# Last tiles and cumulative sums of two heads in one transfer each, and nine early transfers asked for by ScalarE

## What was changed

The 64-row last tiles of Q, K and V of the two heads of a pair come in one transfer instead of two, and so do both heads' rows of cum_bc and of cum_tail; the semaphore counts waited for are lowered to suit. The bytes are the same. A pair's Q, K and V so take three issues each instead of four, and cum_bc and cum_tail one each instead of two. ScalarE, in place of SyncE, issues the Q rows of pair 1 (right behind those of pair 0) and the V rows of pairs 0 and 1 (behind its two copies into cum_tail).

```diff
--- before.py
+++ after.py
@@ -799,32 +799,29 @@
         block = ctx.enter_context(nc.Block())
+        def load_v(eng, p):
+            dst, loaded, pair = v_f[p % 2], v_loaded[p % 2], slice(2 * p, 2 * p + 2)
+            for hh in range(2):
+                eng.dma_start(dst[:, hh, 0:FULL, :], vf[2 * p + hh, 0:FULL * P, :].rearrange("(t r) d -> r t d", r=P)).then_inc(loaded, 16)
+            eng.dma_start(dst[0:TAIL, :, FULL, :], vf[pair, FULL * P:S, :].rearrange("h r d -> r h d")).then_inc(loaded, 16)
+
         def load_rows(eng, p, src, raw_rows):
-            dst, loaded = raw_rows[p % 2], qk_loaded[p % 2]
+            dst, loaded, pair = raw_rows[p % 2], qk_loaded[p % 2], slice(2 * p, 2 * p + 2)
             for hh in range(2):
-                n = p * 2 + hh
-                eng.dma_start(dst[:, 0:FULL, hh, :], src[n, 0:FULL * P, :].rearrange("(t r) d -> r t d", r=P)).then_inc(loaded, 16)
-                eng.dma_start(dst[0:TAIL, FULL, hh, :], src[n, FULL * P:S, :]).then_inc(loaded, 16)
+                eng.dma_start(dst[:, 0:FULL, hh, :], src[2 * p + hh, 0:FULL * P, :].rearrange("(t r) d -> r t d", r=P)).then_inc(loaded, 16)
+            eng.dma_start(dst[0:TAIL, FULL, :, :], src[pair, FULL * P:S, :].rearrange("h r d -> r h d")).then_inc(loaded, 16)
         @block.sync
         def _(sp):
-            def load_v(p):
-                dst, loaded = v_f[p % 2], v_loaded[p % 2]
-                for hh in range(2):
-                    n = p * 2 + hh
-                    sp.dma_start(dst[:, hh, 0:FULL, :], vf[n, 0:FULL * P, :].rearrange("(t r) d -> r t d", r=P)
-                                 ).then_inc(loaded, 16)
-                    sp.dma_start(dst[0:TAIL, hh, FULL, :], vf[n, FULL * P:S, :]).then_inc(loaded, 16)
-
             def load_cum(p):
-                for hh in range(2):
-                    sp.dma_start(cum_bc[p % 2][:, hh, :], cum_dram[2 * p + hh:2 * p + hh + 1, 0:FULL * P].to_broadcast([P, FULL * P])
-                                 ).then_inc(cum_loaded[p % 2], 16)
+                base = cum_dram[2 * p:2 * p + 1, 0:FULL * P]
+                src = bass.AP(base.tensor, base.offset, [[0, P], [S, 2], [1, FULL * P]])
+                sp.dma_start(cum_bc[p % 2][:, :, :], src).then_inc(cum_loaded[p % 2], 16)
             def load_tail(p):
-                for hh in range(2):
-                    sp.dma_start(cum_tail[hh * TAIL:hh * TAIL + TAIL, :],
-                                 cum_dram[2 * p + hh:2 * p + hh + 1, :].to_broadcast([TAIL, S])).then_inc(tail_loaded, 16)
+                base = cum_dram[2 * p:2 * p + 1, :]
+                src = bass.AP(base.tensor, base.offset, [[S, 2], [0, TAIL], [1, S]])
+                sp.dma_start(cum_tail[:, :], src).then_inc(tail_loaded, 16)
             def load_raw(k):
                 kind, n = raw_order[k]
@@ -856,14 +853,10 @@
             sp.dma_start(cum_dram, cum).then_inc(cum_stored, 16)
             sp.wait_ge(cum_stored, 16)
             load_cum(0)
-            load_rows(sp, 1, qf, q_raw)
             load_rows(sp, 1, kf, k_raw)
-            sp.wait_ge(zeroed, 2)
-            load_v(0)
             load_cum(1)
             sp.wait_ge(z_done, 2)
             load_tail(1)
-            load_v(1)
             for kind, a, b, c in order:
                 if kind == "Q" and b == 2 and a + 2 < PAIRS:
                     sp.wait_ge(ring_ready, ring_use[kind, a, b, c] + 1)
@@ -879,7 +872,7 @@
                     next_raw("gv", 0)
                 elif kind == "PV0" and a + 2 < PAIRS:
                     sp.wait_ge(ring_ready, ring_use[kind, a, b, c] + 1)
-                    load_v(a + 2)
+                    load_v(sp, a + 2)
                 elif kind == "S" and b == FULL - 1:
                     if a and a + 1 < PAIRS:
                         sp.wait_ge(z_done, 2 * (unit(a, FULL) + 1))
@@ -943,7 +936,7 @@
                 if kind == "M":
                     if b == FULL:
                         if a:
-                            pool.wait_ge(tail_loaded, a * 32)
+                            pool.wait_ge(tail_loaded, a * 16)
                         else:
                             pool.wait_ge(cum_copied, 2)
                         apart(pool)
@@ -951,7 +944,7 @@
                         nc.gpsimd.tensor_tensor(x, x, mask_t[:, :], ALU.add).then_inc(mask_done, 1)
                     else:
                         if b == FULL - 1:
-                            pool.wait_ge(cum_loaded[a % 2], (a // 2 + 1) * 32)
+                            pool.wait_ge(cum_loaded[a % 2], (a // 2 + 1) * 16)
                         else:
                             pool.wait_ge(z_done, 2 * unit(a, b))
                         apart(pool)
@@ -1361,9 +1354,13 @@
                 nc.scalar.activation(b_block(name, HI), src, ACT.Copy).then_inc(blocks_hi, 1)
             load_rows(act, 0, qf, q_raw)
+            load_rows(act, 1, qf, q_raw)
             for n, (dst, src) in enumerate(spread_copies):
                 act.wait_ge(cum_spread, n + 1)
                 nc.scalar.activation(dst, src, ACT.Copy).then_inc(cum_copied, 1)
+            act.wait_ge(zeroed, 2)
+            for p in range(2):
+                load_v(act, p)
             for kind, a, b, c in order:
                 if kind == "T":
                     n = ring_use[kind, a, b, c]
@@ -1575,7 +1572,7 @@
                         ring_taken(pe, ring_before[n])
                 if kind == "Q":
                     if b == 0:
-                        pe.wait_ge(qk_loaded[a % 2], (a // 2 + 1) * 128)
+                        pe.wait_ge(qk_loaded[a % 2], (a // 2 + 1) * 96)
                     apart(pe)
                     if b < 2:
                         src = (q_raw, k_raw)[b][a % 2]
@@ -1648,7 +1645,7 @@
                     mm.then_inc(ring_ready, 1)
                 elif kind == "PV1":
                     ring_taken(pe, ring_use["T", a, 2, 1])
-                    pe.wait_ge(v_loaded[a % 2], (a // 2 + 1) * 64)
+                    pe.wait_ge(v_loaded[a % 2], (a // 2 + 1) * 48)
                     apart(pe)
                     for kb in range(TILES):
                         c0 = max(kb * P - Q0, 0)
```

## The computation

```python
# q, k, v: (4, 8, 576, 64) f32; s: (4, 8, 576) f32
scores = (q @ k.T) / sqrt(64)                       # per head, 576 x 576, causal
cum = cumsum(max(s, 0), axis=-1)
bias = -(cum[:, :, :, None] - cum[:, :, None, :])   # row minus column
scores = where(causal, -1e9, scores + minimum(bias, 0))
attn = softmax(scores)                              # sum + 1e-9
x = (attn @ v) -> (2304, 512)
x = moe(x)    # rms norm, gate and value products to 1536, silu, product back to 512
x = moe2(x)   # the same without the norm
```

## The kernel as it stood

| what | value |
|---|---|
| median of 3 runs | 1105.86 us (1104.86 to 1106.27) |
| the profiled execution | 1105.01 us, span 1103.2 us |
| PE busy | 1065.6 us (97%) |
| PEld busy | 955.0 us (87%) |
| DVE busy | 701.3 us (64%) |
| POOL busy | 695.1 us (63%) |
| ACT busy | 612.0 us (55%) |
| chain that ended last, PE's share | 82% |
| mean granted TensorE clock | 0.99 |

### Its profile

How to read it: one execution, slowest core, us unless ns; L and a number is a source line. 1 busy time by engine, 2 the same in 40 slices (tenths; PEclk the granted TensorE clock), 3 DMA queues, 4 the chain that set the end, 5 groups by cost and what they waited for, 6 DMA issues and landing times.

```text
span 1103.2 us, 19203 instructions
## 1 busy us (share of the span) xinstructions
PE 1065.6 (97%) x6150; PEld 955.0 (87%) x6150; DVE 701.3 (64%) x1340; ACT 612.0 (55%) x1315; POOL 695.1 (63%) x750
## 2 busy tenths in 40 slices
PE   7898999999999999989899999999999999999998
PEld 3566998997788888877799999999779999999986
DVE  6575742455355536869498745877877885488742
ACT  4576563656466657655455544655555555366532
POOL 3575576656566865757488682786836869268731
PEclk9898999999999999999999999999999999999999
DMA  6753554444444453423322231122321223112211
GB/s 147 180 141 99 147 147 126 109 126 128 154 121 132 144 151 91 118 64 96 124 59 77 78 99 35 58 78 77 96 96 39 78 82 93 56 39 78 77 39 58
DMA packets 183907, 108.60 MB, mean 98 GB/s; under 512 B 64832, under 2 KB 163136, under 8 KB 183808
## 3 DMA queue, kind: packets, MB, share of 16 engines
q1 hardware_dynamic: 182592, 107.07, 34.3%
q10 hardware_dynamic: 1216, 0.30, 0.1%
HBM read 102.54 MB, written 4.79 MB: 97 GB/s over the span
## 4 chain that ended last, share of the span: by engine, by line
PE 82%; DVE 8%; issue 4%; POOL 2%; ACT 2%; DMA 0%; DVEq 0%; POOLq 0%; ACTq 0%; SPq 0%
PE psum L1741 30%; PE psum L1567 21%; PE psum L1701 19%; PE psum L1638 3%; PE psum L1656 3%; PE psum L1618 2%; DVE x_t L1211 1%; PE psum L1646 1%; DVE probs L1136 1%; DVE u_sp L1062 1%; PE psum L1583 1%; DVE sq_sum L1150 1%; DVE wo_sp L1193 1%; PE psum L1607 1%; PE psum L1624 1%
## 5 line engine op out<-in xcount | busy, mean ns | idle before, releaser
L1741 PE MATMUL psum<-b_sp,a_sp 128*128 128x384 f32 x2016 | 352.9, 335 | 2.7 <-ACT p L1483 1.3
L1741 PEld LDWEIGHTS psum<-b_sp,a_sp 128*128 128x128 f32 x2016 | 348.8, 188 | 6.4 <-issue 3.6
L1701 PE MATMUL psum<-xs,gv_sp 128*128 128x384 f32 x1152 | 236.1, 348 | 0.0
L1701 PEld LDWEIGHTS psum<-xs,gv_sp 128*128 128x128 f32 x1152 | 195.7, 189 | 10.1 <-issue 6.3
L939 POOL TENSOR_TENSOR wo_sp<-raw,wo_sp 128x512 fp32r<-128x512 f32 x88 | 120.4, 1371 | 109.7 <-ACT wo_sp L1338 109.6
L932 POOL TENSOR_TENSOR gv_sp<-raw,gv_sp 128x1024 fp32r<-128x1024 f32 x48 | 116.4, 2424 | 75.1 <-ACT gv_sp L1331 75.0
L1567 PE MATMUL psum<-u_sp,wo_sp 128*128 128x384 f32 x864 | 161.2, 342 | 0.3 <-POOL wo_sp L939 0.3
L1567 PE MATMUL psum<-wo_sp,u_sp 128*128 128x512 f32 x648 | 155.9, 398 | 5.6 <-DVE wo_sp L1193 3.6
L1567 PEld LDWEIGHTS psum<-wo_sp,u_sp 128*128 128x128 f32 x648 | 120.6, 188 | 38.6 <-issue 9.0
L1567 PEld LDWEIGHTS psum<-u_sp,wo_sp 128*128 128x128 f32 x864 | 150.5, 188 | 3.2 <-issue 2.5
L1062 DVE TENSOR_TENSOR u_sp<-u_raw,u_sp 128x384 fp32r<-128x384 f32 (+1 forms) x96 | 107.9, 1124 | 63.5 <-ACT u_sp L1348 62.7
(11 more groups left out here) (124 smaller groups left out, 1472.5 us busy)
## 6 DMA issues: line engine op xcount, KB each, us to landing
raw<-in_moe_w_gate SPq DMA_DIRECT2D x96, 256.0 KB, 3.0
raw<-in_moe_w_val SPq DMA_DIRECT2D x96, 256.0 KB, 3.4
raw<-in_moe_w_out SPq DMA_DIRECT2D x96, 256.0 KB, 3.0
cum_bc<-cum_scratch SPq DMA_DIRECT2D x32, 256.0 KB, 4.0
cum_tail<-cum_scratch SPq DMA_DIRECT2D x30, 144.0 KB, 3.9
k_raw<-in_k SPq DMA_DIRECT2D x32, 128.0 KB, 2.5
v_f<-in_v SPq DMA_DIRECT2D x32, 128.0 KB, 2.5
q_raw<-in_q SPq DMA_DIRECT2D x30, 128.0 KB, 2.7
```

The source lines that it names most:

```text
L1701: mm = nc.tensor.matmul(psum[:, bank, 0:W], w_sp[:, w, int(g), kt, :], x_sp[:, x, kt, c * W:(c + 1) * W], start=kt == 0 and (w, x) == PASS ...
L1741: mm = nc.tensor.matmul(psum[:, bank, 0:W], a_sp[n % GV_RING][:, w, A_PLACE[a_name], kt, :], b_sp[:, B_PLACE[b_name], x, kt, :], start=fre ...
```

## A guess before measuring

TensorE was taken to bound most of the kernel, with a late transfer of the pair-2 sums stalling early attention; removing 6.28 us gave 1105.9 - 6.3 = 1099.6 us, stated as 1099.5 us, range 1097.5 to 1102.5 us.

## Timing with the edit

The kernel needs nearly the same time, 0.23% more.

The change makes the kernel slightly slower: 1108.30 us median of 12 runs (1105.52 to 1109.54) against 1106.02 us for the kernel before (12 runs, 1104.86 to 1106.84). The ratio is 1.0023, with a 95% interval of 1.0016 to 1.0031. The forecast was 1099.5 us.

What follows compares the result with a forecast made beforehand.

Steps and rivals of the forecast that it cites:

- with the same 7.7 us: Pair-2 last-tile sums: requested near 27 us, they land near 35 us, about when the scores are ready.
- The request for the pair-2 sums: SyncE's list before pair 2: over 10 us of issuing removed, counted as 7 us because of buffer waits; request near 27 us.
- The estimate of 0.6 us for an issue: SyncE's issues ahead of the pair-2 sums: each takes roughly 0.6 us, estimated from the 1.40 us that two take.
- The sum of 6.28 us: Last-tile scores to PV product: pair 2's 11.77 us falls to pair 1's 5.49 us; 6.28 us go, reaching the end.
- ScalarE's issues: Start of the kernel: ScalarE's own issues fall before its first exponential and should cost nothing.
- The prediction's own way to a slower result: Larger sums transfer behind weights in full queues lands as late; small-row transfers take longer: 1107 us, chance of slower 0.03.
- The two-head transfers of small rows: All 16 pairs: these transfers take longer, part of the way to 1107 us.
- The chance of 0.03 for slower: Whole kernel: chance of slower 0.03, beside 0.91 for faster and 0.06 for within 0.2%.

## Review

### Why the prediction was wrong

**The main cause.** The two heads' rows of cum_tail, the broadcast sums that the last tiles need, come in one transfer whose source has the two heads as its slowest dimension, and this one transfer costs 9 to 12 us: 10.5 and 11.7 us within the change, 9.2 us alone. With cum_tail alone put back to two transfers, the rest of the change in place, the kernel took 1097.78 us, against 1108.30 us with the whole change and 1105.94 us for the kernel before. With one transfer still, but its source walked rows first and heads second, it took 1096.57 us; that order puts the sums on other partitions than the kernel needs, so it shows the price and is not a remedy. With cum_tail merged in the kernel before and nothing else, it took 1115.11 us. The timelines show where the time goes: from the last-tile scores to the PV product (probabilities times V) the change takes 6.06 us in pair 1 and 13.85 us in pair 2, and with cum_tail in two transfers 4.72 and 4.84 us, which is 10.3 us less. In the changed kernel the DMA engines' mean busy share sinks to 0.14 at 51 GB/s between 41 and 42 us, with the pair-2 sums still awaited, where two busy engines of sixteen would show 0.125, and 14 more packets per transfer appear when the order is turned: both fit a transfer that runs on two of the sixteen engines. No run shows the single engines. The Trainium skill, "DMA: Bandwidth & Descriptors", section "Why a DMA increments its semaphore by 16 and not by 1", says that the number of engines is the largest up to 16 that divides the slowest dimension of both sides; for 2 heads against 128 partitions that is 2, and for 64 rows it is 16. The runs here agree with it: 210 packets more for 15 transfers is 14 each. Its section "Rules for kernel authors" tells authors to put a dimension that is a multiple of 16 outermost.

**The step that failed: the pair-2 sums, asked for earlier, were to land "with the same 7.7 us", near 35 us.** The time from request to use of two 144 KB transfers was taken over for one of 288 KB in a new form. It took 12.2 us, and the sums were used at 44.42 us. Size has little to do with it: turned round, the 288 KB transfer lands after a median of 4.5 us, where each half took 3.9 us before. For two transfers the step would have held: put back, they were used 8.0 us after the request, at 35.66 us.

**The request for the pair-2 sums was to go out 7 us earlier, since SyncE has twenty issues fewer ahead of it: wrong for the change, nearly right without the slow transfer.** The request moved from 34.13 us only to 32.21 us. The same slow transfer, sent for pair 1 at 14.83 us, also holds up its own queue: an issue of Q rows behind it took 3.93 us. With cum_tail in two transfers the request goes out at 27.68 us, and with the order turned at 27.24 us, 6.5 and 6.9 us earlier. The issues did not count alike, though. Eleven of the twenty stood ahead of the request for the pair-1 sums, which must wait until VectorE has used those of pair 0, and that request came only 1.1 us earlier in the change (14.83 for 15.95 us): SyncE stood 4.8 us waiting ahead of it. The estimate of 0.6 us for an issue was drawn from two that took 1.40 us, which is 0.70 us each; single issues took 0.52 to 0.59 us with short gaps between.

**The sum of 6.28 us, the stretch of pair 2 from last-tile scores to PV product (11.77 us) brought down to that of pair 1 (5.49 us) and carried to the end: right in kind, short in size.** The change without the slow transfer gains 8.2 us (1105.94 - 1097.78), and 9.4 us with the order turned. The 5.49 us of pair 1 were no undisturbed measure: with cum_tail in two transfers that stretch takes 4.72 us in pair 1 and 4.84 us in pair 2. So 6.9 us go in pair 2 and 0.8 us in pair 1, on which the sum counted nothing. The PV products show the same: in the kernel before, those of pair 1 began at 27.52 us and those of pair 2 at 46.20 us; with cum_tail in two transfers they began at 26.63 and 38.38 us, 0.9 and 7.8 us earlier. The 2.65 us that VectorE still waits there cost TensorE only 0.15 us, and with the order turned, where VectorE does not wait for the sums, the PV products of pair 2 begin no earlier, at 38.48 us. What makes that kernel another 1.2 us faster comes later and is not shown; the times of the two overlap (1096.98 to 1098.88 and 1095.79 to 1097.41 us).

**ScalarE's issues were to cost nothing: right.** Its last one ends at 12.40 us in the change, and its first exponential starts at 14.83 us. With ScalarE's early transfers alone moved, in the kernel before, the time is 1100.52 us, a gain of 5.4 us and about two thirds of what the change without the slow transfer gives.

**The prediction's own way to a slower result named the right transfer and a wrong reason.** It let the sums land late because the transfer is larger and sits behind the weights in full queues, at 1107 us; that this is close to 1108.30 us is luck. The engines were well filled in the first part of the wait (0.77 from 36 to 40 us), but nearly empty in the last, and the transfer for pair 1, sent before any weights, already took 9.3 us from issue to use. Behind the same six weight transfers the sums in two transfers were used 8.0 us after the request, and with the order turned after 6.3 us without a wait. The two-head transfers of small rows that it also feared are in both kernels that took 1096.57 and 1097.78 us. The chance of 0.03 for slower was far too small for a transfer whose access pattern was new and whose landing time no row showed.

### What to carry to other kernels

When transfers are merged, read the new access pattern's dimensions before counting the saved issues: a slowest dimension of 2, here two heads ahead of a broadcast, turned a gain of 8.2 us into a loss of 2.3 us. In a profile such a transfer shows as a wait for DMA that goes on while the mean DMA share is near 2/16 (once what was sent ahead of it has drained), with the transfers behind it on the same queue late too (10.0 us instead of 5.0). Judge a merged transfer by a landing time measured in its own form. Where the few groups cannot stand behind a long dimension such as the 64 rows here, keep the transfers apart: two transfers of 144 KB cost this kernel one issue more per pair and saved 10.5 us. And issues saved ahead of a point at which the issuing engine must wait anyway bring little: eleven of them brought 1.1 us here.

### What the runs showed of the hardware that was not expected

- The merged cum_tail transfer, which the packets put on two engines, stops more than itself: the issuing engine stood in one instruction for 3.93 us behind it (0.64 us with cum_tail in two transfers), and 512 KB transfers behind it took 10.0 us against 5.0 us without it. An issue can stand long without it too: behind the six weight transfers that of the turned cum_tail took 2.08 us.
- A transfer of 288 KB with the 64 rows outermost lands only 0.6 us later in the median than one of 144 KB (4.5 against 3.9 us).
- The granted clock fell during TensorE's wait in the changed kernel: 1.00 until 42 us, 0.50 (1.2 of 2.4 GHz) from 43 us on, and still 0.50 when work began again at 45.30 us, so that the first products ran slow (four of 64x384 in 1.65 us against 0.92 us in pair 1). With cum_tail in two transfers or with the order turned TensorE did not stop there, and the clock stayed at 1.00 through 50 us. The wait's price is thus more than its length: against the kernel with two transfers the stretch of pair 2 is 9.0 us longer, for an idle time of 7.54 us.
